# The last two token-mix units of a sample are computed in the next sample's stage

## What was changed

Units 10 and 11 of a sample (CARRIED) are no longer computed in that sample's stage. Their steps, one value tile of both units at a time, go into the next stage: tile 0 into the last slot of the stage itself (CARRY_SLOT -1, run at slot 23), tiles 1 to 8 into slots 0 to 7 of the next one, each ahead of the projection that leads to that tile being overwritten. They are gated in slot 8, split in slots 8 and 10, projected in slots 10 and 11, and copied and stored after that. Units 0 and 1 now start in slot 9: tiles 0 to 2 in slot 9, 3 to 5 in slot 10, 6 to 8 in slot 11. Stage 1 has nothing carried into it. In the last stage the carried steps stand beside the value projections, two units instead of four go along with the value tiles there, and the mix banks rotate over four. The hardware loop over stages 1 and 2 is written out on TensorE, VectorE, ScalarE and SyncE.

```diff
-HEAD_SLOT = [min(t + HEAD_LAG, HEAD_END) for t in range(NT)]
-U_SLOT = {0: (0, 5), 1: (1, 0), 2: (1, 1), 3: (1, 1)}
+HEAD_SLOT = [9, 9, 9, 10, 10, 10, 11, 11, 11]
+U_SLOT = {0: (0, 5), 1: (0, 7), 2: (1, 1), 3: (1, 1)}
-STEPS.update({slot: n for slot, n in zip(SLOTS[HEAD_END + 1:], (7, 7, 7, 7, 8, 9, 9, 9, 9, 9, 9))})
+STEPS.update({slot: n for slot, n in zip(SLOTS[HEAD_END + 1:], (8, 7, 7, 7, 7, 7, 7, 7, 7, 8))})
+CARRIED = (UNITS - 2, UNITS - 1)
+OWN = UNITS - len(CARRIED)
+CARRY_SLOT = (-1, 0, 1, 2, 3, 4, 5, 6, 7)
+CARRY_GATE = 8
+CARRY_HI = dict(zip(CARRIED, (8, 10)))
+CARRY_OUT = dict(zip(CARRIED, (10, 11)))
+CARRY_COPY = 11
+def carries(i, kind):
+    return KINDS[kind][1] and i > 1
...
-LAST_U = {4: 0, 5: 1, 6: 2, 7: 3}
-LAST_HEAD = 4
+LAST_HEAD = 2
+LAST_BANKS = 4
+LAST_U = {5: 0, 6: 1}
...
-        return (Sb[0], Sb[1], Q, Dn)[unit % LAST_HEAD] if kind == "last" else Sb[unit % HEAD]
+        return (Q, Dn, Sb[0], Sb[1])[unit % LAST_BANKS] if kind == "last" else Sb[unit % HEAD]
...
# VectorE
-                last_slot = spatial and at == len(SLOTS) - 1
-                if last_slot:
-                    gate(UNITS - 1)
+                if at == CARRY_GATE and carries(i, kind):
+                    for unit in CARRIED:
+                        gate(unit, i - 1, earlier(kind))
...
+                if carries(i, kind):
+                    for unit in CARRIED:
+                        if CARRY_HI[unit] == at:
+                            gate_lo(unit, i - 1)
...
# TensorE
+            def carried_steps(at):
+                if carries(i, kind):
+                    for s in range(NT):
+                        if CARRY_SLOT[s] == at:
+                            for unit in CARRIED:
+                                mix_step(unit, s, i - 1, earlier(kind))
...
             if kind == "last":
                 for t in range(NT):
+                    carried_steps(t)
                     value_project(t)
...
                     for s in range(NT):
+                        if unit == LAST_HEAD and s in (5, 8):
+                            out_project(CARRIED[s > 5], i - 1)
...
+                if at == 0:
+                    carried_steps(at)
                 up(g, j)
                 if j == R_SLOT:
                     receptance(g)
+                if at > 0:
+                    carried_steps(at)
...
                     if at < NT:
                         value_project(at)
+                    for unit in CARRIED:
+                        if carries(i, kind) and CARRY_OUT[unit] == at:
+                            out_project(unit, i - 1)
...
+                    for s in range(NT):
+                        if CARRY_SLOT[s] + len(SLOTS) == at:
+                            for unit in CARRIED:
+                                mix_step(unit, s)
...
-        with pe.Fori(1, B - 1) as i:
+        for i in range(1, B - 1):
             stages(i, "full")
```

More of the change, by code:

```diff
@@ L119, with earlier @@
 HEAD_END = NT + HEAD_LAG - 2
-HEAD_SLOT = [min(t + HEAD_LAG, HEAD_END) for t in range(NT)]
-U_SLOT = {0: (0, 5), 1: (1, 0), 2: (1, 1), 3: (1, 1)}
+HEAD_SLOT = [9, 9, 9, 10, 10, 10, 11, 11, 11]
+U_SLOT = {0: (0, 5), 1: (0, 7), 2: (1, 1), 3: (1, 1)}
 STEPS = {slot: 0 for slot in SLOTS}
-STEPS.update({slot: n for slot, n in zip(SLOTS[HEAD_END + 1:], (7, 7, 7, 7, 8, 9, 9, 9, 9, 9, 9))})
-assert sum(STEPS.values()) == (UNITS - HEAD) * NT
+STEPS.update({slot: n for slot, n in zip(SLOTS[HEAD_END + 1:], (8, 7, 7, 7, 7, 7, 7, 7, 7, 8))})
+CARRIED = (UNITS - 2, UNITS - 1)
+OWN = UNITS - len(CARRIED)
+assert sum(STEPS.values()) == (OWN - HEAD) * NT
+CARRY_SLOT = (-1, 0, 1, 2, 3, 4, 5, 6, 7)
[3 more added lines that the diff above has]
+CARRY_COPY = 11
+def earlier(kind):
+    return "final" if kind == "last" else "full"
+def carries(i, kind):
+    return KINDS[kind][1] and i > 1
 OUT_AFTER = 3
@@ L137, in placed @@
                 ends[HEAD + done // NT - 1] = at
-    for n in range(UNITS):
+    for n in range(OWN):
         gates[n] = max(ends[n], gates.get(n - 1, 0)) + 1
@@ L143 @@
 GATES = placed()
-assert GATES[UNITS - 1] < len(SLOTS)
+assert GATES[OWN - 1] < len(SLOTS)
 def gated(slot):
     at = SLOTS.index(slot)
-    return [n for n in range(UNITS) if GATES[n] == at]
+    return [n for n in range(OWN) if GATES[n] == at]
 def put_out(slot):
     at = SLOTS.index(slot)
-    return [n for n in range(UNITS) if min(GATES[n] + 1, len(SLOTS) - 1) == at]
+    return [n for n in range(OWN) if min(GATES[n] + 1, len(SLOTS) - 1) == at]
 def projected(slot):
@@ L169 @@
     "final": (True, True, False), "last": (False, True, False)}
-LAST_U = {4: 0, 5: 1, 6: 2, 7: 3}
-LAST_HEAD = 4
+LAST_HEAD = 2
+LAST_BANKS = 4
+LAST_U = {5: 0, 6: 1}
 def last_outs(unit):
-    first = 2 * (unit - LAST_HEAD)
-    return [first, first + 1] if first + 1 < unit else [unit - 1] if first >= unit - 1 and unit > 6 else []
+    return {2: [], 3: [0, 1], 4: [2, 3]}.get(unit, [unit - 1])
 assert sum([last_outs(n) for n in range(LAST_HEAD, UNITS)], []) == list(range(UNITS - 1))
@@ L198, in a_order @@
                 o.append(("u", LAST_U[t]))
-        o += [("u", n) for n in range(NC, UNITS)]
+        o += [("u", n) for n in range(LAST_HEAD, UNITS)]
     else:
@@ L447, in body @@
                 load_v(i + 1)
+            if carries(i, kind):
+                store(i - 1, NG - 1)
+            if lead:
                 load_q(i + 1, 0, i * NG + 3)
@@ L450, in body @@
             if spatial:
-                for g in range(NG):
+                for g in range(NG - 1):
                     store(i, g)
         body(0, "first")
-        with sp.Fori(1, B - 1) as i:
+        for i in range(1, B - 1):
             body(i, "full")
         body(B - 1, "final")
+        store(B - 1, NG - 1)
         for g in range(NG):
@@ L639, in gate_relu @@
                 pb = bank(("u", unit))
-                if unit >= NC:
-                    act.wait_ge(sm["gt_set"], (i - 1) * UNITS + unit - NC + 1)
+                wait(act, sm["gt_set"], (i - 1) * UNITS + unit - NC + 1)
                 sc.activation(u[c][:, 0:n], pb[:, 0:n], ACT.Relu).then_inc(sm["a_drained"], 1)
@@ L653, in value_hi, with gate_hi, out_copy @@
                 copy(vn_hi[t][:, :], value_tile(t)[:, :]).then_inc(sm["vn_hi_set"], 1)
-            def gate_hi(unit):
+            def gate_hi(unit, i=i):
                 n, e = tok(unit // NC)[1], (i - 1) * UNITS + unit
                 act.wait_ge(sm["gt_set"], e + 1)
-                if unit > 0:
-                    act.wait_ge(sm["out_used"], e)
+                wait(act, sm["out_used"], e)
                 copy(gt_hi[:, 0:n], gt[unit % 2][:, 0:n]).then_inc(sm["gt_hi_set"], 1)
-            def out_copy(g):
+            def out_copy(g, i=i):
                 n = tok(g)[1]
@@ L688, in stages @@
                 value_hi(NT - 1)
+                for unit in CARRIED:
+                    gate_hi(unit, i - 1)
+                out_copy(NG - 1, i - 1)
                 for unit in range(LAST_HEAD, UNITS + 1):
@@ L703, in stages @@
                 relu(g, j)
-                last_slot = spatial and at == len(SLOTS) - 1
-                if last_slot:
-                    gate_hi(UNITS - 1)
                 if j == plan.mix and more(kind, g):
@@ L709, in stages @@
                 square(g, j)
-                if spatial and not last_slot:
+                if spatial:
                     for unit in gated((g, j)):
                         gate_hi(unit)
+                if carries(i, kind):
+                    for unit in CARRIED:
+                        if CARRY_HI[unit] == at:
+                            gate_hi(unit, i - 1)
                 if j == R_SLOT:
@@ L738, in stages @@
                             out_copy(unit // NC)
+                    if at == CARRY_COPY and carries(i, kind):
+                        out_copy(NG - 1, i - 1)
                     if 2 <= at < NT + 2:
@@ L745, in _ @@
         stages(0, "first")
-        with act.Fori(1, B - 1) as i:
+        for i in range(1, B - 1):
             stages(i, "full")
@@ L942, in value_lo, with gate, gate_lo @@
                   .then_inc(sm["vn_lo_set"], 1)
-            def gate(unit):
+            def gate(unit, i=i, kind=kind):
                 g, c = divmod(unit, NC)
                 n, e = tok(g)[1], (i - 1) * UNITS + unit
-                drained(("u", unit))
+                dve.wait_ge(sm["a_drained"], a_use(i, ("u", unit), kind)[1] + 1)
                 dve.wait_ge(sm["s_full"], e + 1)
-                if unit > 1:
-                    dve.wait_ge(sm["out_used"], e - 1)
+                wait(dve, sm["out_used"], e - 1)
                 v_.tensor_tensor(gt[unit % 2][:, 0:n], mix_bank(kind, unit)[:, 0:n], u[c][:, 0:n], ALU.mult) \
                   .then_inc(sm["gt_set"], 1)
-            def gate_lo(unit):
+            def gate_lo(unit, i=i):
                 n, e = tok(unit // NC)[1], (i - 1) * UNITS + unit
@@ L1005, in stages @@
                     mix(G, n, g + 1, 0)
-                if last_slot:
```

(30 more changed lines are left out.)

## What the kernel has to compute

```python
q_p, k_p = (phi(q), phi(k))            # 64 products of two 8-wide maps, per head
kv = np.einsum('bhsf,bhsd->bhfd', k_p, v); z = np.sum(k_p, axis=2)
x = num / den                          # (4, 1088, 128) after the transpose
...
xk = mu_k * x + (1.0 - mu_k) * x_prev
v = np.maximum(xk @ w_k, 0.0) ** 2 @ w_v
y = 1.0 / (1.0 + np.exp(-(xr @ w_r))) * v
...
h = np.maximum(y @ w_in, 0.0)          # d_ff = 1024
u, v = (h[..., :d_ff // 2], h[..., d_ff // 2:])
v_n = (v - mu) / np.sqrt(var + 1e-06)
v_s = np.einsum('ts,bsd->btd', w_spatial, v_n) + b_spatial[None, :, None]
return ((u * v_s) @ w_out)
```

## Baseline

| | |
|---|---|
| time, median of 3 (lowest to highest) | 499.82 us (499.24 to 501.81) |
| profiled execution: its time, its span | 499.27 us, 497.5 us |
| TensorE (PE) busy | 472.4 us, 95% |
| VectorE (DVE) busy | 267.5 us, 54% |
| ScalarE (ACT) busy | 243.1 us, 49% |
| GpSimd (POOL) busy | 52.4 us, 11% |
| chain that ended last | PE 81%, DVE 9%, ACT 4%, issue 3% |
| granted TensorE clock | 0.999 |

### Profiler output for the unedited kernel

The page is one execution under the profiler, slowest core; times in us unless marked ns, Lnnn a source line. Parts: engine busy times, 40 slices in busy tenths (PEclk is TensorE's granted clock), DMA queues, the critical chain, the costliest instruction groups (busy, mean ns, idle before and its releaser), DMA issues.

```text
span 497.5 us, 8022 instructions
## 1 busy us (share of the span) xinstructions
PE 472.4 (95%) x2784; PEld 439.4 (88%) x2784; DVE 267.5 (54%) x567; ACT 243.1 (49%) x529; POOL 52.4 (11%) x97
## 2 busy tenths in 40 slices
PE   8999979999999998999999998999999999999996
PEld 8856657889999997988999998897899998899996
DVE  4366788784254336976253434778434434843221
ACT  2396579783234336876233333888333333532221
POOL 4300002320000000430000000233000000420000
PEclk9999999999999999999999999999999999999999
DMA  7970001002001001002000000000000000000000
GB/s 230 401 178 18 8 10 58 2 3 61 2 0 33 2 17 44 28 0 62 0 0 32 0 1 15 27 1 0 2 0 17 2 16 14 0 1 1 17 17 13
DMA packets 12284, 16.57 MB, mean 33 GB/s; under 512 B 1184, under 2 KB 10272, under 8 KB 12256
## 3 DMA queue, kind: packets, MB, share of 16 engines
q1 hardware_dynamic: 10656, 10.89, 7.1%
q0 software_dynamic: 1456, 5.30, 3.2%
q10 hardware_dynamic: 144, 0.00, 0.0%
HBM read 13.96 MB, written 2.23 MB: 33 GB/s over the span
## 4 chain that ended last, share of the span: by engine, by line
PE 81%; DVE 9%; ACT 4%; issue 3%; DMA 1%; SPq 0%; DVEq 0%; POOL 0%; ACTq 0%; POOLq 0%
PE bank L1064 22%; PE bank L1066 20%; PE bank L1065 20%; PE bank L1139 3%; PE bank L1103 3%; PE bank L1176 2%; PE bank L1157 2%; PE bank L1236 2%; PE bank L1235 2%; DMA vraw<-vx 1%; PE bank L1126 1%; DVE ws_lo L791 1%; PE bank L1114 1%; PE bank L1089 1%; PE bank L1071 1%
## 5 line engine op out<-in xcount | busy, mean ns | idle before, releaser
L1064 PE MATMUL bank<-ws_hi,vn_hi 128*128 128x384 f32 (+1 forms) x384 | 127.7, 332 | 6.2 <-DVE vn_lo L941 4.8
L1066 PE MATMUL bank<-ws_hi,vn_lo 128*128 128x384 f32 (+1 forms) x384 | 126.1, 328 | 0.0
L1065 PE MATMUL bank<-ws_lo,vn_hi 128*128 128x384 f32 (+1 forms) x384 | 126.1, 328 | 0.0
L1064 PEld LDWEIGHTS bank<-ws_hi,vn_hi 128*128 128x128 f32 x384 | 72.1, 188 | 10.1 <-DVE vn_lo L941 7.4
L1065 PEld LDWEIGHTS bank<-ws_lo,vn_hi 128*128 128x128 f32 x384 | 72.2, 188 | 0.6
L1066 PEld LDWEIGHTS bank<-ws_hi,vn_lo 128*128 128x128 f32 x384 | 72.1, 188 | 0.0
L606 ACT ACTIVATE k<-bank 128x384 f32<-128x384 f32 (+1 forms) x96 | 45.2, 471 | 48.6 <-PE bank L1066 33.5
L642 ACT ACTIVATE u<-bank 128x384 f32<-128x384 f32 (+1 forms) x48 | 22.8, 474 | 75.3 <-PE bank L1066 75.0
L499 POOL TENSOR_TENSOR rstd<-mv,scalars 128x1 f32<-128x1 f32 x36 | 16.5, 459 | 380.5 <-DVE mv L927 380.5
L515 ACT ACTIVATE gt_hi<-gt 128x384 fp32r<-128x384 f32 (+1 forms) x48 | 24.3, 506 | 59.2 <-PE bank L1066 42.9
L957 DVE TENSOR_TENSOR gt_lo<-gt,gt_hi 128x384 fp32r<-128x384 f32 (+1 forms) x48 | 25.6, 534 | 48.3 <-ACT gt_hi L515 48.3
(11 more groups left out here) (129 smaller groups left out, 910.7 us busy)
## 6 DMA issues: line engine op xcount, KB each, us to landing
ws<-wsT POOLq DMA_DIRECT2D x8, 544.0 KB, 9.0
kraw<-kT SPq DMA_DIRECT2D x4, 544.0 KB, 4.2
vraw<-vx SPq DMA_DIRECT2D x4, 528.0 KB, 4.7
qraw<-qT SPq DMA_DIRECT2D x8, 192.0 KB, 2.9
outT<-ob SPq DMA_DIRECT2D x8, 192.0 KB, 1.9
qraw<-qT SPq DMA_DIRECT2D x4, 160.0 KB, 2.2
outT<-ob SPq DMA_DIRECT2D x4, 160.0 KB, 1.8
raw_half<-wsT POOLq DMA_DIRECT2D x2, 272.0 KB, 15.6
```

Of the source, the lines that this page charges most:

```text
L1064: mm(dst, w[0], x[0], start=start, stop=False)
L1065: mm(dst, w[0], x[1], start=False, stop=False)
L1066: return mm(dst, w[1], x[0], start=False, stop=stop)
```

## Measured

The edit saved 1.6% of the run time.

| | before | after |
|---|---|---|
| median of the runs taken together | 500.81 us | 491.97 us (491.68 to 494.36) |
| ratio, 95% interval | | 0.9837 (0.98 to 0.9873) |
| profiled span | 497.5 us | 490.0 us |
| TensorE busy | 472.4 us | 470.7 us |
| rest of the span | 25.1 us | 19.3 us |

The kernel is 1.6% faster. The kernel before stands here at 500.81 us and not at 499.82 us because a fourth run of it, 502.12 us, was added; its runs lie between 499.24 and 502.12 us.

The account below looks back on a forecast made before the run. The prediction took TensorE, busy 95% of the span, to set the time, with only its 25 us of idle time movable. Terms 3 - 2.7 - 2.7 - 1.5 = -3.9 us gave about 495.9 us; it predicted 496.0 us, range 492.5 to 500.5.

Parts of the forecast that it names:

- TensorE bounds, and only its idle time can move: Whole span: TensorE is busy 95%, no matmul is taken away, so only its 25 us of idle time can change.
- Stage 1 loses 3 us: Stage 1, nothing carried in: ten steps, 5.3 us, move from slots 4 to 8 to 9 to 11; 3 us lost.
- Stages 2 and 3 gain 2.7 us each: Each stage: 1.1 us at the border, 0.9 before the y bank, the rest from value-tile waits.
- The border wait of 1.13 us comes back three times: Stage ends: three of four waits for the last gated unit's low part go, 1.13 us each; the kernel's end keeps its.
- Filling slots 0 to 3 is what gains beside the border: Stages 2 and 3: carried steps fill slots 0 to 3, which had none; TensorE was busy 2.12 us of 3 there.
- The last stage gains 1.5 us: Last stage: carrying the last two units saves 1.5 us.
- The unrolled loop counts nothing: Loop over stages 1 and 2: writing it out was put at nothing.
- The way it could have failed: VectorE and ScalarE hold early slots everywhere: stage 1 loses 5.3 us, only border waits, 3.4 us, return; about 501.7 us.

## Review

### Why the sum came out at half of the gain

**What caused the outcome.** The kernel went from 500.81 to 491.97 us. TensorE does the same 2784 matmuls and waits less. The cause is that the carried mix steps, which need nothing of the new sample, stand in the early slots, where the other work of TensorE follows chains through VectorE and ScalarE. With the same units carried, but all their steps in the last slot of their own stage, the kernel took 501.75 us (1.0051 of before); with the steps spread over slots 0 to 7 it takes 491.97 us (0.9837). That is 9.9 us by the profiled spans, 3.1 in stage 2, 3.7 in stage 3 and 3.1 in the last stage. Against the kernel before only 7.5 us of the span remain, since the rest of the change (units 0 and 1 from slot 9 on, steps heaped in slot 23) costs about 2.4 us when the early slots are left empty.

**TensorE bounds, and only its idle time can move: nearly right.** Of 7.5 us, 5.8 are idle time. The other 1.7 us are TensorE's busy time, 472.4 to 470.7 us with the same matmuls. A wait takes more of TensorE's time than its shown length. At the border between stages 1 and 2 of the kernel before, where one stage ends and the next begins, the wait for the low part of the last unit is shown as 1.15 us, but the two starts around it are 1.46 us apart instead of 0.147, and the next start follows after 0.25 us instead of 0.147. That is 1.42 us lost, 0.26 us more than shown, and this part counts as busy. The kernel before has 33 idle stretches of TensorE and the changed one 25; eight times 0.26 is 2.1 us, an estimate, where 1.7 us were measured. The sum took waits at their shown length and left that out. The Trainium skill, in Perfetto Trace Analysis, section "Identifying the Most-Contended Engine", warns that matmul busy share is a poor measure of how near TensorE is to its limit, because matmuls are pipelined; by this the trace agrees, as busy time changed by 1.7 us and work did not.

**Stage 1 loses 3 us: mis-sized, it loses 0.7 to 1.1 us.** This term, with nothing carried in and units 0 and 1 started late, is the largest single miss. With units 0 and 1 put back to their old slots in stage 1 alone, the kernel took 491.32 us, 0.65 us less (the intervals overlap), and its trace shows stage 1 shorter by 0.8 us, or by 1.1 us above the median distances. The prediction weighed only what leaves slots 4 to 8 and how far they shorten. Over four slots they did shorten by just 1.57 us (12.49 to 10.92 us between the value projections of slots 4 and 8) for four pairs of steps, 4.2 us, moved out of them. That total was about as forecast, but for another reason. The forecast was that slots with a full VectorE hardly shorten and the later ones do. The window it read for slot 4 (82 to 85 us) lies ahead of the first moved step, which starts at 86.46 us. In slots 4 and 5 VectorE was in fact busy 3.06 of 3.13 and 3.28 of 3.35 us, and the stretches still shortened by 0.72 and 0.64 us of 1.05; it was the last one that grew by 0.75 us, by a wait of 1.40 us for the low part of the next input. The prediction also left out what the late start gives back: in slots 8 to 11 the old order had waited 1.2 us for the value tiles, and from slot 9 on they are ready.

**Stages 2 and 3 gain 2.7 us each: right in direction, too small.** They gained 3.4 and 4.1 us above the median distances, or 3.5 and 3.7 us between equal places of the stages. The waits alone fell by 2.6 and 2.9 us, nearly the forecast; the rest is what a wait takes beyond its shown length. That the waits came out so near is in part luck. In stage 2 the wait at the border (1.15 us), the one for y (0.9 us) and those for the value tiles (1.2 us, where the forecast had left 0.7 us for them) went, 3.2 us together. The wait for qp grew by 0.8 us there, a term the forecast had not. It grew in every kernel with units 10 and 11 carried, and its cause was not looked into.

**The border wait of 1.13 us comes back three times: it did (of four such waits the trace after shows only the one at the end), but the reason given was too short.** The prediction held that the wait goes when the last unit's projection no longer follows straight behind its mix. With the projection of the last unit alone moved past the border, the wait for its low part vanished, and one of 2.11 us for the next input's low part took its place; the kernel took 501.77 us, no faster than before. In the changed kernel both waits are gone but for 0.16 us. There TensorE has the carried steps to do meanwhile, and VectorE has finished with the last gated unit before it starts on the new input; the share of each was not measured.

**Filling slots 0 to 3 is what gains beside the border: half right.** With the eight early steps of the two units (tiles 5 to 8) in slots 0 to 3 alone the kernel took 497.71 us, in slots 4 to 7 alone 495.4 us, and with the sixteen steps of tiles 1 to 8 spread over slots 0 to 7 491.97 us. In slots 4 to 7 they take the place that units 0 and 1 left; without them TensorE waits 1.4 us in slot 8 for the low part of the next input.

**The last stage gains 1.5 us: near, 1.1 us.** What went there is its border wait of 1.15 us; the waits for value tiles are 1.2 us before and 1.1 us after. But it hangs on the carried steps more than the forecast knew: with all of them in slot 23 it waits 3.6 us for value tiles.

**The unrolled loop counts nothing: right.** The kernel before with only the loop written out took 1.0008 of its time (0.9993 to 1.0024).

**The way it could have failed** was that VectorE and ScalarE hold the early slots, with 501.7 us. That is true of empty slots: with no step in them, slots 0 to 8 of stage 2 still take 22.59 us, in which TensorE is busy 19.70 us. With the steps in, they take 24.75 us, in which it is busy 24.68 us. So 40 matmuls more, 4.98 us of busy time, were bought for 2.16 us. That the kernel with all carried steps in slot 23 took 501.75 us, just the time named for the failure, is chance: the terms named for it were 5.3 us lost in stage 1, where 0.7 to 1.1 us were, and 3.4 us won at the borders.

What was not tried is a kernel with the old slots for units 0 and 1 throughout and units 10 and 11 carried as well, which both want the same two mix banks.

### What to carry to other kernels

Where an engine that bounds the kernel follows chains through other engines for part of each stage, hold back work of the stage before that depends on nothing new and lay it in small pieces into exactly those slots; gathered in one place, the last slot, it gave nothing here (501.75 us against 491.97 us spread out). Before a wait is counted as a gain, look for the next chain that ends just behind it: at this border the second wait was shown as 0.16 us, and became 2.11 us when the first one went. Take a wait at the distance between the starts around it, not at its shown length. When work is moved later, count also the waits that it had met in its old place, not only the hole that it leaves.

### What the runs showed of the hardware

A wait costs TensorE about 0.26 us beyond its shown length. The matmul ahead of it is shown as busy for 0.31 us at 320 columns, though in the stream the next start comes after 0.147 us, so 0.16 us of the loss stand as busy time. Behind it, the distance to the second start was 0.25 us for 320 columns (0.147 us in the stream) and 0.25 to 0.29 us for 384 columns (0.175 us in the stream), 0.10 us more.

The streams here, with a weight load for each matmul, showed 147 and 175 ns from start to start at a granted clock of 0.999. The Trainium skill, in TensorE: Matmul & The Clock Gate, section "Back-to-back issue gap", puts the isolated distance at full clock at N/2.4 + 2.5 ns, an estimate of 136 ns for 320 and 163 ns for 384 columns. The measured distances are 7 and 8% longer, and the measurement decides.
